# Reordering the attention passes and the token mixing of a fused attention and MLP kernel

### What does this kernel compute?

```python
def _attn_ref(q, k, v):                       # factor = 4, D = 64
    out_d = sm_attn(q_d, k_d, v_d)            # q_d, k_d, v_d: means of 4 tokens
    out_up = np.repeat(out_d, factor, axis=2)
    mask = np.abs(pos[:, None] - pos[None, :]) < factor
    scores = np.where(mask, scale * np.matmul(q, k.transpose(0, 1, 3, 2)), -1e9)
    ...
    return out_up + np.matmul(attn, v)        # softmax(scores)

def _moe_ref(x, U, V, w_ch1, w_ch2):          # x (4, 576, 512), U (576, 32), V (32, 576)
    h = x.transpose(0, 2, 1) @ U @ V
    u = x + h.transpose(0, 2, 1)
    return u + np.maximum(u @ w_ch1, 0.0) @ w_ch2      # 2048 hidden

def _moe2_ref(x, w_in, conv_w, w_out):        # 1024 hidden, three taps along the tokens
    h = np.maximum(x @ w_in, 0.0)
    ...
    return h * sigmoid(conv_out) @ w_out
```

### Which lines change?

It has five parts. In passes 16 and 17 `relu` and `residual_h` of the dense chunk go behind the second copy of the pooled probabilities and behind the rounding and the residual of the mixing. The low rows of the mixing matrix V come from one VectorE operation in pass 4 over all 128 rows (`take` holds 0 or -1 for each row), in place of two GpSimd operations in pass 2, and the split of weights begins one pass later (7 slots within the passes, not 8). `pooled_scores(2)` goes ahead of the transposes, between two halves of the filler matmuls. In passes 0 to 3 the local exponentials go ahead of the copies of the pooled probabilities, and the reciprocals and the pooling of q and k ahead of the store of a pair. The last block of `mix_down` reads all 128 rows (rows past the sequence meet zero rows of U), not 64.

```diff
--- before.py
+++ after.py
@@ -60,7 +60,7 @@
 MASKED = -1e9 / SCALE
 TAPS = 3
 STAGES = 4
-SPLIT_AT = (3, 4, 5, 6, 7, 8, 9, 10)
+SPLIT_AT = (4, 5, 6, 7, 8, 9, 10)
 ROUND_AT = 10
 COPIES = 4
 W_ORDER = ([("w1", m) for m in range(8)] + [("w2", m) for m in range(8)]
@@ -120,7 +120,8 @@
         safe = sb("safe", [128, 2, NW + 4], stack=att)
         rec = sb("rec", [128, 2, NW + 4], stack=att)
         biasd = sb("biasd", [GH, 2, 4], stack=att)
-        sb("att_rest", [128, 2544], stack=att)
+        take = sb("take", [128, 1], stack=att)
+        sb("att_rest", [128, 2543], stack=att)
         xq = sb("xq", [128, 2, TB, 128], stack=att)
         um = sb("um", [128, TB, COPIES * RANK], stack=att)
         vm = sb("vm", [COPIES * RANK, SEQ], stack=att)
@@ -407,11 +408,6 @@
 
                 pool.wait_ge(vm_loaded, 16)
                 g.tensor_copy(vm4[:], vm[:]).then_inc(vm_hi_made, 1)
-                pool.wait_ge(vm_hi_made, 1)
-                for low in (slice(RANK, 2 * RANK), slice(3 * RANK, 4 * RANK)):
-                    g.tensor_tensor(vm4[low, :], vm[low, :], vm4[low, :].bitcast(F32),
-                                    ALU.subtract).then_inc(vm_made, 1)
-                pool.wait_ge(vm_made, 2)
 
             def residual_x(k):
 
@@ -448,7 +444,7 @@
 
 
             normalise_pooled(NP - 1)
-            for n in range(8, 2 * MC):
+            for n in range(len(SPLIT_AT), 2 * MC):
                 if W_ORDER[n] == ("w2", 8):
                     pool.wait_ge(pt1_ready, NP)
                 if W_ORDER[n] in (("w2", 12), ("w1", 8)):
@@ -579,6 +575,8 @@
 
             def mix_down(n):
                 pe.wait_ge(xq_ready, n + 1)
                 if n == 0:
                     pe.wait_ge(um_loaded, 16)
@@ -586,14 +584,13 @@
                 if n >= NP - 2:
                     pe.wait_ge(zlo_ready, n)
                 for blk in range(TB):
-                    rows = rows_of(blk)
-                    last = t.matmul(z_ps, um[0:rows, blk, :], xq[0:rows, n % 2, blk, :],
+                    last = t.matmul(z_ps, um[:, blk, :], xq[:, n % 2, blk, :],
                                     start=blk == 0, stop=blk == TB - 1, skip_group_check=True)
                 last.then_inc(z_added, 1)
 
             def mix_up(n, s):
                 pe.wait_ge(zlo_ready, n + 1)
-                pe.wait_ge(vm_made, 2)
+                pe.wait_ge(vm_made, 1)
                 if n < NP - 3:
                     if s == 0:
                         pe.wait_ge(plt_ready, n + 4)
@@ -656,7 +653,10 @@
                 if n < NP:
                     local_scores(n)
                 if n in (1, 2):
-                    keep_busy(6)
+                    keep_busy(6 if n == 1 else 3)
+                if n == 2:
+                    pooled_scores(n)
+                    keep_busy(3)
                 if n == NP:
                     pe.wait_ge(lsub_ready, NP)
                 if n >= NP:
@@ -669,9 +669,9 @@
                     mix_up(n - 5, 0)
                 if n >= 2:
                     first_transposes(n - 2)
-                if n < NP:
+                if n < NP and n != 2:
                     pooled_scores(n)
-                else:
+                if n >= NP:
                     hidden(0, n - NP, (KC - 1,))
                 if n < 2:
                     keep_busy(8 if n == 0 else 4)
@@ -831,15 +831,17 @@
             for n in range(NP + 2):
                 if 2 <= n < NP + 2:
                     copy_transposed(n - 2)
+                if n < 4:
+                    local_exponentials(n)
                 if 2 <= n < NP + 2:
                     copy_first(n - 2)
                 if n >= 4:
                     round_z(n - 4)
+                if 2 <= n < NP + 2:
+                    copy_second(n - 2)
                 if n >= NP:
                     relu(0, n - NP)
-                if 2 <= n < NP + 2:
-                    copy_second(n - 2)
-                if n < NP:
+                if 4 <= n < NP:
                     local_exponentials(n)
                 if n == ROUND_AT:
                     act.wait_ge(u_stored, 2 * KC)
@@ -993,6 +995,12 @@
                 v.tensor_tensor(z4[low, n % 2, :], z_ps[low, :], z4[low, n % 2, :].bitcast(F32),
                                 ALU.subtract).then_inc(zlo_ready, 1)
 
+            def residual_vm():
+
+                dve.wait_ge(vm_hi_made, 1)
+                v.scalar_tensor_tensor(vm4[:], vm4[:].bitcast(F32), take[:, 0:1], vm[:], ALU.mult,
+                                       ALU.add).then_inc(vm_made, 1)
+
             def add_mix(n, s):
                 dve.wait_ge(u_ready, 2 * n + s + 1)
                 at = n // PAIRS * XB + s * TN
@@ -1019,6 +1027,8 @@
 
             v.memset(sums[:, :, :, 0:1], 1.0).then_inc(eps_made, 1)
             v.memset(sums[:, :, :, 1:2], 1e-9).then_inc(eps_made, 1)
+            for c in range(COPIES):
+                v.memset(take[RANK * c:RANK * c + RANK, :], -float(c % 2))
             dve.wait_ge(eps_made, 2)
             pool_qk(0)
             for n in range(NP + 2):
@@ -1028,8 +1038,6 @@
                     last_reciprocals()
                 if n >= 5:
                     add_mix(n - 5, 0)
-                if n >= NP:
-                    residual_h(0, n - NP)
                 if n >= 4:
                     residual_z(n - 4)
                 if n < NP:
@@ -1038,14 +1046,22 @@
                     add_mix(n - 5, 1)
                 if n < NP:
                     guarded_sums(n)
+                if n >= NP:
+                    residual_h(0, n - NP)
                 if n == 2:
                     dve.wait_ge(consts_made, 5 + BATCH)
+                if n < 4:
+                    reciprocals(n)
+                    if n + 1 not in EARLY:
+                        pool_qk(n + 1)
+                if n == 4:
+                    residual_vm()
                 if 2 <= n < NP + 2:
                     store_pair(n - 2)
-                if n < NP:
+                if 4 <= n < NP:
                     reciprocals(n)
-                if n + 1 < NP and n + 1 not in EARLY:
-                    pool_qk(n + 1)
+                    if n + 1 < NP:
+                        pool_qk(n + 1)
             residual_h(0, 2)
             residual_z(NP - 2)
             add_mix(NP - 3, 0)
```

### Where does the old version spend its time?

The page is one execution under the profiler, slowest core; times in us unless marked ns, Lnnn a source line. Parts: engine busy times, 40 slices in busy tenths (PEclk is TensorE's granted clock), DMA queues, the critical chain, the costliest instruction groups (busy, mean ns, idle before and its releaser), DMA issues.

```text
span 736.7 us, 12190 instructions
## 1 busy us (share of the span) xinstructions
PE 726.0 (99%) x4961; PEld 636.0 (86%) x4961; DVE 296.9 (40%) x534; ACT 233.3 (32%) x547; POOL 178.9 (24%) x230
## 2 busy tenths in 40 slices
PE   8899998999999999999999999999999999999998
PEld 4688887888888888888888888888888888888887
DVE  6899993211221112211221113111384665739291
ACT  3666764111111112110210111110173644637271
POOL 7898879970000000000000003434100000000000
PEclk9999999999999999999999999999999999999999
DMA  9766443440000000000000001210000001010101
GB/s 299 251 205 225 172 131 88 136 121 1 1 0 1 1 1 0 1 1 0 1 1 1 0 1 44 57 49 24 0 1 32 22 13 39 1 51 2 52 1 51
DMA packets 16230, 38.28 MB, mean 52 GB/s; under 512 B 1968, under 2 KB 4528, under 8 KB 16176
## 3 DMA queue, kind: packets, MB, share of 16 engines
q1 hardware_dynamic: 16176, 37.51, 16.0%
HBM read 32.78 MB, written 4.72 MB: 51 GB/s over the span
## 4 chain that ended last, share of the span: by engine, by line
PE 95%; POOL 3%; issue 1%; DMA 1%; DVE 0%; ACT 0%; SPq 0%; POOLq 0%
PE ps L480 27%; PE ps L482 27%; PE ps L481 27%; PE ps L590 3%; PE ps L553 2%; PE ps L577 1%; PE ps L563 1%; PE ps L526 1%; PE ps L516 1%; PE ps L496 1%; PE ps L509 1%; PE ps L612 1%; DMA qk<-qk_t 1%; POOL vt L383 1%; POOL pl L394 1%
## 5 line engine op out<-in xcount | busy, mean ns | idle before, releaser
L1013 DVE SCALAR_TENSOR_TENSOR h_lo<-ps,h_hi 128x462 fp32r<-128x462 f32 (+1 forms) x80 | 51.1, 639 | 316.9 <-ACT h_hi L829 316.9
L829 ACT ACTIVATE h_hi<-ps 128x462 fp32r<-128x462 f32 (+1 forms) x80 | 44.5, 557 | 336.7 <-PE ps L482 336.5
L480 PE MATMUL ps<-x_hi,wa_a 128*128 128x462 f32 (+1 forms) x320 | 119.6, 374 | 0.0
L481 PE MATMUL ps<-x_lo,wa_a 128*128 128x462 f32 (+1 forms) x320 | 119.4, 373 | 0.0
L482 PE MATMUL ps<-h_hi,wb 128*128 128x462 f32 (+1 forms) x320 | 119.3, 373 | 0.0
L482 PE MATMUL ps<-x_hi,wa_a 128*128 128x462 f32 (+1 forms) x320 | 119.2, 372 | 0.0
L480 PE MATMUL ps<-h_hi,wb 128*128 128x462 f32 (+1 forms) x320 | 119.1, 372 | 0.0
L481 PE MATMUL ps<-h_lo,wb 128*128 128x462 f32 (+1 forms) x320 | 118.6, 370 | 0.0
L425 POOL CAST wa_a<-stage 128x512 fp32r<-128x512 f32 x16 | 9.8, 612 | 303.4 <-PE ps L482 303.4
L480 PEld LDWEIGHTS ps<-x_hi,wa_a 128*128 128x128 f32 x320 | 60.4, 189 | 7.2
L482 PEld LDWEIGHTS ps<-h_hi,wb 128*128 128x128 f32 x320 | 60.2, 188 | 7.2
(11 more groups left out here) (100 smaller groups left out, 1056.2 us busy)
## 6 DMA issues: line engine op xcount, KB each, us to landing
stage<-w_slots SPq DMA_DIRECT2D x48, 256.0 KB, 2.7
qk<-qk_t SPq DMA_DIRECT2D x16, 586.0 KB, 5.9
vw<-v_win SPq DMA_DIRECT2D x16, 320.0 KB, 3.0
vg<-v_grp SPq DMA_DIRECT2D x16, 288.0 KB
out_t<-ostage SPq DMA_DIRECT2D x12, 231.0 KB, 2.1
out_t<-ostage SPq DMA_DIRECT2D x4, 230.5 KB, 2.0
out_t<-ostage SPq DMA_DIRECT2D x4, 230.0 KB, 2.1
um<-u_mix SPq DMA_DIRECT2D x1, 320.0 KB, 10.7
```

The source lines that it names most:

```text
L480: t.matmul(dst, w_lo, a_hi, start=start, stop=False)
L481: t.matmul(dst, w_hi, a_lo, start=False, stop=False)
L829: a.activation(h_hi[:, m % 4, 0:TILES[tile]], h_ps(m, TILES[tile]), ACT.Relu).then_inc(hhi_ready, 1)
L1013: v.scalar_tensor_tensor(h_lo[:, m % 4, 0:w], h_ps(m, w), 0.0, h_hi[:, m % 4, 0:w].bitcast(F32), ALU.max, ALU.subtract).then_inc(hlo_ready, 1)
```

### How fast was the old version?

| what | value |
|---|---|
| time, median of 3 runs | 738.63 us (738.4 to 741.43) |
| profiled execution, own time | 738.5 us |
| its span in the profile | 736.7 us |
| granted TensorE clock over the span | 1.0 of full speed |
| TensorE matmul (PE) busy | 726.0 us (99%) |
| VectorE (DVE) busy | 296.9 us (40%) |
| ScalarE (ACT) busy | 233.3 us (32%) |
| GpSimd (POOL) busy | 178.9 us (24%) |
| chain that ended last, share of PE | 95% |

### What was expected?

The prediction took TensorE to bound the whole kernel, attention passes included, waiting for other engines only in a few places. Its terms summed as 738.6 - 2.6 - 2.2 - 1.8 + 1.1 = 733.1 us, range 730.2 to 736.8.

### Did it help?

The kernel now needs 0.73% less time.

| what | before | after |
|---|---|---|
| time, median of 6 runs each | 738.62 us (738.4 to 741.43) | 734.83 us (733.01 to 734.89) |
| ratio after to before, 95% interval | | 0.9927 (0.9906 to 0.9949) |
| profiled execution, own time | 738.5 us | 734.84 us |
| its span | 736.7 us | 733.0 us |
| granted TensorE clock, mean over that span | 1.0 | 0.998 |

By the medians the changed kernel is 3.79 us, 0.5%, faster; by the ratio over all executions 0.7%. The six executions of after are not alike: five took 734.73 to 734.89 us (mean granted clock about 0.998), one took 733.01 us at a clock of 1.0. The profile is of one of the five.

A forecast was written before the change was run, and what follows sets the result against it.

The forecast's parts named there:

- Two waits of 1.3 us in the last two passes go, 2.6 us: Passes 16 and 17: `local_output` waits 1.3 us each for the mixing's low part; nearly all of 2.6 us goes.
- The 64-row block costs 0.11 us in each of 16 passes, 1.8 us: Weight load behind `mix_down` starts 0.11 us late, put down to the 64-row block; about 1.8 us gained over 16 pairs.
- other loads follow at once: Weight loads other than the one behind `mix_down` were said to start without its 0.11 us gap.
- Low rows off GpSimd and earlier reciprocals: 2.2 of 2.6 us of waits for pooled probabilities go: TensorE's two waits for pooled probabilities normalised by GpSimd, 2.6 us in all, were to shrink by 2.2 us.
- in no TensorE path: Low rows as one VectorE operation, estimated at 0.8 us, were claimed to hold up nothing TensorE needs.
- The other wait, 1.12 us in pass 3: TensorE's wait in pass 3 for pooled probabilities that GpSimd normalises, claimed to shrink with earlier reciprocals.
- The new order of the early passes costs 1.1 us: Passes 2 and 3: the copy of pooled probabilities stands behind an exponential, which may cost TensorE 1.1 us.
- The way to slower: Pass 3's exponential waits for VectorE's subtraction, several passes slip some 2 us, near 740 us; slower by over 0.5%: 0.04.
- The extra weight split behind the passes is harmless: GpSimd's extra weight split falls after the passes, well ahead of use; no cost in the sum.

### Why was the prediction right?

The time, 734.83 us, lies in the range of 730.2 to 736.8 us, and the sign was right. The centre, 733.1 us, is what the changed kernel takes at full clock (732.63 to 733.52 us in four executions). That it lies so near is in part luck: one term was 1.2 to 1.5 us too large, one 0.6 us too small and one 0.2 to 0.5 us too large, and these errors cancel. The main cause of the gain is the last passes, which got 4.32 us shorter: moving the dense chunk's ReLU and residual behind the mixing took away two waits of 1.3 us, and by itself it shortens the passes by 2.69 us (736.17 against 738.89 us); the full last block of the down-mixing by itself shortens them by 2.40 us (736.14 us), 1.61 us of it in the same last passes.

- *Two waits of 1.3 us in the last two passes go, 2.6 us.* Right. With that reorder alone the stretch from pass 1 to the end of the passes got 2.69 us shorter and no other wait grew.
- *The 64-row block costs 0.11 us in each of 16 passes, 1.8 us.* That the block costs TensorE time was right; the size and the place were off. The 0.11 us were the gap behind the group of weight loads, but the group itself also got 0.19 us shorter (1.39 to 1.20 us). (That other loads follow at once was misread: in the same passes some stand 0.19 to 0.26 us idle.) In the last passes both parts are gained: the up-mixing started 1.41 us after the start of the down-mixing and now starts 1.04 us after it, 0.37 us. In a steady pass only 0.08 us is gained, since the up-mixing also waits for ScalarE's copy of the transposes, and starts 0.15 us behind its end. In sum 2.40 us. That a switch of the block's rows costs TensorE time agrees with the Trainium skill, "TensorEngine Tiling (Array Packing)", Key Properties, which says that changing the tiling mode drains the engine; no run here separates the drain from other effects of a 64-row load.
- *Low rows off GpSimd and earlier reciprocals: 2.2 of 2.6 us of waits for pooled probabilities go.* This is the term that failed most. The step was that the VectorE operation lies "in no TensorE path". The wait of 1.44 us in pass 4 does go (8.17 to 6.67 us with that part alone), but in pass 5 the up-mixing waits for VectorE's add, which the 0.81 us operation makes late (7.45 against 6.93 us). The part alone is worth 0.98 us in these two passes, and 0.66 us over all passes of its trace, in which a wait for q and k from DMA made pass 3 0.32 us longer. The other wait, 1.12 us in pass 3, was credited to the earlier reciprocals. They do come earlier, and no wait for GpSimd is left there, but at full clock TensorE then waits 0.88 and 0.31 us for ScalarE's copies in the same pass, so that nothing is gained.
- *The new order of the early passes costs 1.1 us.* The direction was right. At full clock passes 2 and 3 together take 0.88 us longer than before (14.05 against 13.17 us). By difference it is 0.60 us: 5.15 us is what the changed kernel saves in the passes, 2.69 + 2.40 + 0.66 = 5.75 us is what the other parts save alone; the two figures differ mostly by the wait for q and k. The sooner pooled scores help that order a little: with them put back passes 2 and 3 take 14.27 us, one wait for the copy behind the exponential grew to 1.30 us, and the passes as a whole got 0.17 us longer. (The median rose by 1.68 us, from 733.15 to 734.83 us, but four of the five executions had a lower clock; the fifth took 733.61 us.) By these figures the change would be faster without its new early order; that kernel was not run.
- *The way to slower: in pass 3 the exponential waits for VectorE's late subtraction, and several passes slip by 2 us.* It happens in small: the exponential waits 0.44 us for it and the copy behind costs TensorE 0.31 us, and pass 4 isn't late any more (6.58 us).
- *Not foreseen: the granted clock.* In five of six executions of the first measurement the mean clock was about 0.998, and in the profiled one the clock was at half from about 21 to 24.4 us, 1.8 us after two waits of 0.82 and 0.49 us in pass 2. The dip costs 0.92 us in pass 3 (7.47 against 6.55 us). Whether these waits bring it about isn't shown: with five filler matmuls in them none of four executions had it, by mean clocks of 0.999 and 1.0 (733.17 us), but without these only one of four executions in a later measurement did (733.15 us).
- *The extra weight split behind the passes is harmless.* Right: TensorE never waits for a split in any of the traces.

In sum for the two profiled executions: -2.69 - 2.40 - 0.66 + 0.60 + 0.87 (the dip, 127.16 against 126.29 us) + 0.58 (a later start of pass 1) = -3.70 us, the difference of the spans (736.7 and 733.0 us). The sum closes by construction, since the early order's 0.60 us is worked out by difference; that order was not run by itself. The 0.58 us belongs to the single execution, not to the change (see the last section).

What stays open: why so many executions of the kernel before (13 of the 24 beside the experiments), two of five with the reorder of the last passes alone, seven of ten with the low rows alone and three of five with the scores put back have a mean clock below 0.9985, and none of six with the full block alone. The one such trace, of the kernel with the low rows alone, shows the fall 1.5 us after a wait of 1.30 us in pass 16, and there it cost 1.59 us. That wait doesn't explain the rest: the full block alone still has it and shows no fall, the reorder alone doesn't have it and shows two, and the profiled execution of the kernel before waits 1.12, 1.44 and twice 1.30 us at a clock of 1.00 throughout.

### What carries over to other kernels?

Work that another engine puts into a shared in-order stream belongs behind whatever the critical engine asks for next, even if it is ready first: here two operations of 0.56 and 0.64 us cost 1.3 us a pass only by their place. When a step on the critical engine gets shorter, look for the second wait of the instruction behind it; it caps the gain (0.08 of 0.37 us here). And when a reorder opens short waits on TensorE, look at the granted clock of the stretch behind them, and compare single executions at the same clock before judging the order: a dip cost 0.92 and 1.59 us here, and two medians 1.68 us apart hid a difference of 0.17 us in the passes.

### What did the runs show of the hardware that was not expected?

The start of the kernel differs between executions by over 1 us without any change to it. Pass 1 began at 8.43 to 9.61 us in the eight traces. The timeline of one execution of the changed kernel and then of another, up to the local scores of pair 0:

```profile
1.38 4.02 PE L647 MATMUL ps<-zeros 128*128 128x512 bf16 x9 [1.38 <-DVE ps L1026]
5.19 0.74 PE L486 MATMUL ps<-mask,idb 128*128 128x320 bf16 x2
5.86 1.33 PE L492 MATMUL ps<-qk 64*58 64x64 f32 x40
```

```profile
1.38 3.75 PE L647 MATMUL ps<-zeros 128*128 128x512 bf16 x9 [1.38 <-DVE ps L1026]
4.97 0.43 PE L486 MATMUL ps<-mask,idb 128*128 128x320 bf16 x2
5.33 0.78 PE L492 MATMUL ps<-qk 64*58 64x64 f32 x40
```

The same 40 matmuls take 1.33 us in one and 0.78 us in the other. In pass 3 of after, where the clock column says 0.50, they took 1.33 us as well, and 0.78 us in pass 4 at 1.00. So the engine was still at half speed there, although the clock column has 1.00 for the first 10 us: it seems to show a level only from the first recorded change on, and durations tell more at the start of a span.

A wait of 0.82 and one of 0.49 us close together were followed by the half clock in one execution and not in another: the trace of the changed kernel at full clock has the same two waits in pass 2 (0.82 and 0.49 us). So these two waits by themselves don't decide whether the clock falls; what does isn't shown.
